# Sums of g's blocks on VectorE instead of GpSimd from the second chunk on

### What does this kernel compute?

```python
attn = sm_attn(q_d, k_d, v_d) repeated 4x + banded attention(q, k, v)   # 4 x 8 heads x 576 x 64
x = attn as (2304 tokens, 512)
h = max(x @ w1, x @ w2, x @ w3)        # 512 -> 768
y = h @ w_out                          # 768 -> 512
h2 = y @ w_in                          # 512 -> 2048
g = maximum(0.01 * h2, h2)
out = g @ w_out2                       # 2048 -> 512
```

### What does the change do?

For pairs 8 to 23 the four sums are VectorE's. The first three stand at the end of a pair's program, behind the last addition, one low part and, where it is not late, one read of an output chain; the fourth stands in the next pair's program ahead of the low parts of blocks 1 and 4. The sums of these pairs count on a semaphore of their own. Pairs 0 to 7 stay on GpSimd.

```diff
--- before.py
+++ after.py
@@ -587,6 +587,7 @@
         piece_sums = sem("piece_sums")
         piece_split = sem("piece_split")
         t_sums = sem("t_sums")
+        t_sums_late = sem("t_sums_late")
         x2_split_pool = sem("x2_split_pool")
         sums_apart = sem("sums_apart")
         fourth_out = sem("fourth_out")
@@ -823,7 +824,11 @@
 
             if n in (0, 1, 5):
                 return g_raw_ready, 4 * quad + {0: 1, 5: 2, 1: 4}[n]
-            return t_sums, 4 * quad + {4: 1, 3: 2, 2: 3, 6: 4}[n]
+            return sums_made(quad, {4: 1, 3: 2, 2: 3, 6: 4}[n])
+
+        def sums_made(quad, i):
+
+            return (t_sums, 4 * quad + i) if quad < NQ else (t_sums_late, 4 * (quad - NQ) + i)
 
         def x2_count(c, n):
 
@@ -1193,7 +1198,8 @@
                     tokens_low(c, NP - 2)
                     tokens_low(c, NP - 1)
                     first_difference(c - 1)
-                token_sums(quad)
+                if c == 0:
+                    token_sums(quad)
                 if c and q == 0:
                     fourth_output(c - 1)
                 if c == 0 and q + 2 < NQ:
@@ -2175,7 +2181,7 @@
                 dve.wait_ge(l1_done, NP * quad + n)
                 if quad >= 2:
 
-                    dve.wait_ge(t_sums, 4 * (quad - 1))
+                    dve.wait_ge(*sums_made(quad - 2, 4))
                     dve.wait_ge(g_split, NP * (quad - 1))
                 elif quad == 1:
                     dve.wait_ge(mlp_done, NG)
@@ -2185,6 +2191,22 @@
                 dve.wait_ge(g_hi_ready, NP * quad + G_ORDER.index(n) + 1)
                 nc.vector.tensor_tensor(g_tile(1, quad, n), g_source(quad, n), g_tile(0, quad, n).bitcast(F32),
                                         ALU.subtract).then_inc(g_split, 1)
+
+            def token_sums(quad):
+
+                y00, y11, y01, _ = g_raw[quad % 2]
+                dve.wait_ge(g_raw_ready, 4 * quad + 3)
+                dve.wait_ge(g_split, NP * quad)
+                nc.vector.tensor_tensor(t_raw[:, 0], y11, y01, ALU.subtract).then_inc(t_sums_late, 1)
+                nc.vector.tensor_tensor(t_raw[:, 1], y01, y00, ALU.subtract).then_inc(t_sums_late, 1)
+                dve.wait_ge(*sums_made(quad, 1))
+                nc.vector.tensor_tensor(t_raw[:, 2], t_raw[:, 0], y00, ALU.add).then_inc(t_sums_late, 1)
+
+            def fourth_sum(quad):
+
+                dve.wait_ge(g_raw_ready, 4 * quad + 4)
+                dve.wait_ge(*sums_made(quad, 3))
+                nc.vector.tensor_tensor(t_raw[:, 3], g_raw[quad % 2][3], t_raw[:, 2], ALU.subtract).then_inc(t_sums_late, 1)
 
             def read_chain(quad, i):
 
@@ -2256,6 +2278,8 @@
                     second_difference(c - 1)
                     output_part(c - 1)
                 if quad:
+                    if quad > NQ:
+                        fourth_sum(quad - 1)
                     g_low(quad - 1, 1)
                     g_low(quad - 1, 4)
                 if after:
@@ -2306,7 +2330,10 @@
                     output_base(c - 1)
                 if quad and not after and not late_read(quad - 1):
                     read_chain(quad - 1, 3)
+                if c:
+                    token_sums(quad)
             last = NQT - 1
+            fourth_sum(last)
             g_low(last, 1)
             g_low(last, 4)
             g_low(last, 3)
```

### Where does the old version spend its time?

How to read it: one execution, slowest core, us unless ns; L and a number is a source line. 1 busy time by engine, 2 the same in 40 slices (tenths; PEclk the granted TensorE clock), 3 DMA queues, 4 the chain that set the end, 5 groups by cost and what they waited for, 6 DMA issues and landing times.

```text
span 747.8 us, 14947 instructions
## 1 busy us (share of the span) xinstructions
PE 726.6 (97%) x5724; PEld 689.9 (92%) x5724; DVE 575.2 (77%) x862; ACT 377.8 (51%) x868; POOL 310.8 (42%) x347
## 2 busy tenths in 40 slices
PE   9999999999999999999999999999999999999995
PEld 7898988888888889999999999998999998999994
DVE  6876898878666573766949899999777799766767
ACT  4675655754354433433556565654544564455441
POOL 3888334233304353441246466455322445242233
PEclk9999999999999999999999999999999999999999
DMA  8553877765635223212585967688876676867722
GB/s 284 191 200 108 241 218 217 211 221 164 189 113 156 87 84 107 85 58 85 177 305 228 388 239 300 279 350 300 342 269 242 232 275 250 314 228 273 282 104 85
DMA packets 81910, 158.52 MB, mean 212 GB/s; under 512 B 7824, under 2 KB 68240, under 8 KB 75696
## 3 DMA queue, kind: packets, MB, share of 16 engines
q1 hardware_dynamic: 81840, 157.57, 60.2%
HBM read 118.75 MB, written 38.80 MB: 211 GB/s over the span
## 4 chain that ended last, share of the span: by engine, by line
PE 77%; DVE 8%; issue 2%; ACT 1%; DMA 0%; POOL 0%; DVEq 0%; SPq 0%; ACTq 0%
PE mlp_ps L1377 8%; PE mlp_ps L1529 8%; PE mlp_ps L1379 8%; PE mlp_ps L1378 7%; PE mlp_ps L1530 7%; PE mlp_ps L1531 7%; PE att_ps L1559 4%; PE att_ps L1560 4%; PE att_ps L1561 4%; PE mlp_ps L1559 3%; PE mlp_ps L1560 3%; PE mlp_ps L1561 3%; PE att_ps L1449 2%; PE att_ps L1450 2%; PE att_ps L1451 2%
## 5 line engine op out<-in xcount | busy, mean ns | idle before, releaser
L1377 PE MATMUL mlp_ps<-x_hi,wa_lo 128*128 128x288 f32 (+1 forms) x288 | 100.9, 350 | 0.1
L1379 PE MATMUL mlp_ps<-x_hi,wa_hi 128*128 128x288 f32 (+1 forms) x288 | 97.2, 338 | 0.0
L1378 PE MATMUL mlp_ps<-x_lo,wa_hi 128*128 128x288 f32 (+1 forms) x288 | 97.1, 337 | 0.0
L2186 DVE TENSOR_TENSOR h_last_b<-wa_raw,h_last_a 128x384 fp32r<-128x384 f32 x72 | 72.5, 1023 | 1.4 <-ACT h_last_a L1846 0.7
L1559 PE MATMUL att_ps<-h_last_a,wa_hi 128*128 128x384 f32 x192 | 64.4, 335 | 1.1 <-DVE wo_plain L2239 0.6
L1561 PE MATMUL att_ps<-h_last_a,wa_hi 128*128 128x384 f32 x192 | 64.2, 334 | 0.0
L1560 PE MATMUL att_ps<-h_last_b,wa_hi 128*128 128x384 f32 x192 | 64.1, 334 | 0.0
L1846 ACT ACTIVATE h_last_a<-wa_raw 128x384 fp32r<-128x384 f32 x96 | 48.6, 520 | 21.3 <-POOL wa_raw L1157 10.4
L1377 PEld LDWEIGHTS mlp_ps<-x_hi,wa_lo 128*128 128x128 f32 x288 | 54.0, 188 | 5.5 <-DVE x_raw L2007 0.3
L1379 PEld LDWEIGHTS mlp_ps<-x_hi,wa_hi 128*128 128x128 f32 x288 | 54.1, 188 | 4.3
L1378 PEld LDWEIGHTS mlp_ps<-x_lo,wa_hi 128*128 128x128 f32 x288 | 54.1, 188 | 4.1
(11 more groups left out here) (243 smaller groups left out, 2328.9 us busy)
## 6 DMA issues: line engine op xcount, KB each, us to landing
wa_hi<-w_scratch SPq DMA_DIRECT2D x24, 1792.0 KB, 9.3
u_even<-u_scratch SPq DMA_DIRECT2D x8, 1792.0 KB, 7.4
u_odd<-u_scratch SPq DMA_DIRECT2D x8, 1792.0 KB, 7.2
kq_in<-in_kq_whole SPq DMA_DIRECT2D x12, 608.0 KB, 5.4
w_scratch<-piece_hi SPq DMA_DIRECT2D x16, 448.0 KB, 3.8
w_scratch<-piece_lo SPq DMA_DIRECT2D x16, 448.0 KB, 4.2
u_scratch<-u_even SPq DMA_DIRECT2D x4, 1792.0 KB, 8.5
u_scratch<-u_odd SPq DMA_DIRECT2D x4, 1792.0 KB, 9.6
```

Source lines behind the costliest of these rows:

```text
L1377: nc.tensor.matmul(ps, wlo, xhi, start=(n == 0), stop=False)
L1378: nc.tensor.matmul(ps, whi, xlo, start=False, stop=False)
L1379: last = nc.tensor.matmul(ps, whi, xhi, start=False, stop=(n == len(pairs) - 1))
L2186: nc.vector.tensor_tensor(g_tile(1, quad, n), g_source(quad, n), g_tile(0, quad, n).bitcast(F32), ALU.subtract).then_inc(g_split, 1)
```

### How fast was the old version?

| | us |
|---|---|
| median of 3 runs | 751.87 |
| profiled execution | 749.58 |
| its span | 747.8 |
| TensorE busy in the span | 726.6 (97%) |
| VectorE busy | 575.2 (77%) |
| ScalarE busy | 377.8 (51%) |
| GpSimd busy | 310.8 (42%) |

### What was expected?

TensorE was taken to bound pairs 8 to 23, busy all 40 us at full clock between 520 and 560 us. Boundaries +1.0 and the end -1.4 on 751.87 gave 751.5 us, range 749.0 to 754.0.

### What happened to the run time?

The kernel needs nearly the same time, 0.34% more.

The kernel became slower: 753.12 us (median of 22 runs, of before 750.32 us in the same comparison), ratio 1.0034 with a 95% interval of 1.0025 to 1.0043, or +1.9 to +3.2 us. One run of each kernel took 1010 us, in a slow state (mean granted TensorE clock 0.655 in the changed kernel's), and is not in the ratio. The profiled execution took 755.18 us, the longest of the others, and its span is 752.9 us, of which only a part is the change's: its first product of the second layer starts at 380.71 us, that of the kernel before at 378.41 us. In the twelve profiles of this study that start lies anywhere from 377.7 to 380.7 us, where no kernel differs from another yet. From that product to the end it is 752.9 - 380.71 = 372.2 us against 747.8 - 378.41 = 369.4 us, +2.8 us, which agrees with the ratio.

The account below looks back on a forecast made before the run.

Parts of the forecast that it names:

- Steady pairs: Pairs away from chunk boundaries: sums earlier, next addition within 0.5 us of its place, TensorE unmoved, 14 pairs times 0.
- the relief of the low parts: Steady pairs: two low parts beside GpSimd sums take 2.66 us together, one without them 0.55, so about 1.5 us return.
- two boundaries times about 0.5 us: At chunk starts, with VectorE busy 39.40 of 40 us, +0.7 us per pair may enter TensorE's wait: +1 us in all.
- the net load of a pair: VectorE in each of 16 pairs: 2.2 us of sums added, about 1.5 us returned by low parts, net +0.7 us.
- the end and its like: Kernel's end: last sums about 2 us sooner, reads move up; 1 us counted as won, but -1.4 in the sum.
- the 1.2 us wait of the last product: TensorE's longest wait after 480 us, at the very end; of it and its like 1 us was counted as won.
- The way to slower that I named: Boundaries: VectorE held up by an activation awaited in order; 4 x 2.2, about 8 us less slack, some 756 us; no chance given.

### Why was the prediction wrong?

The forecast was 751.5 us against 751.87, a hair faster. The kernel came out slower, by 2.6 us in the ratio (1.0034). The direction did not hold. That the absolute time, 753.12 us, lay inside the range of 749.0 to 754.0 is luck: the range is five us wide, and the sum starts from 751.87 us, a median of three runs of which one was the 1010 us run, while 22 runs put the kernel before at 750.32 us.

**The main cause.** The second layer works in three chunks, and at each of the two boundaries between them VectorE runs one operation after the other without a pause. There the three sums were put into its program ahead of the second difference of the finished chunk, for which a product of TensorE waits. They delay it by 3.04 us at the first boundary, and TensorE stands still for 2.05 us there and 1.52 us at the second one, where it had not waited for that operation at all. With the sums of the two pairs that open a chunk alone back on GpSimd, the other 14 still on VectorE, the ratio to the kernel before was 0.9989; with only these two on VectorE it was 1.0073; and with the sums of all 16 on VectorE but the second difference and the output part behind it ahead of them it was 0.9998.

**Steady pairs: right for TensorE.** I counted 14 pairs times nothing, as VectorE has room there. TensorE is busy for 40 of 40 us in the stretches from 520 to 600 and from 640 to 680 us, as before; VectorE has 2.65 us more in 40 us from 520 on (2.75 pairs of 14.57 us), about 1.0 us per pair where I estimated 0.7. I had read the relief of the low parts from the costlier of two alternating pairs: two low parts took 2.66 us there, 1.84 us in the pair in front, and take 1.21 us undisturbed, so 1.5 us return in one pair and 0.6 us in the other.

**The step that failed: two boundaries times about 0.5 us.** The prediction put the boundaries at +1 us in all. I saw that VectorE was busy for 39.40 of 40 us there, and then carried only the net load of a pair, +0.7 us, into the path. But the net is an average over a pair. What TensorE waits for is one operation, and that one sits behind the new sums and in front of the low parts that pay them back. The question was what stands behind the new operations in VectorE's program, and the diff answers it: the second difference comes at the start of the next pair. TensorE's lost time (late starts of matmuls, summed from the traces) grew from 2.8 to 4.4 us at the first boundary and from 2.2 to 3.2 us at the second, 2.6 us instead of 1.0.

**A term that was missing.** One of the sums took 2.19 us instead of 0.55, since GpSimd's output of the finished chunk (2.08 us) ran beside it. I had used exactly this slowing as a gain, for the low parts beside the GpSimd sums, and did not ask which other GpSimd operations the moved sums would land beside. It is 1.6 of the 3.04 us. With that GpSimd operation put later the sum took 0.55 us and the wait at the first boundary fell from 2.05 to 0.41 us, but the ratio only to 1.0023 (1.0012 to 1.0034): the operation then slowed a low part to 1.75 us, and TensorE waited 1.14 us for the output behind that. Here the cost moved to another operation of a full engine instead of going away.

**The gain was over-counted.** I took 1.4 us for the end and its like in the sum, although the text counts 1 us as won; no row stands behind the other 0.4. The end gained 0.4 us (lost time 2.4 before, 2.0 after), in the wait before an output product (0.65 to 0.21 us); the 1.2 us wait of the last product that I had counted as won stayed at 1.27 us. Winning it alone would probably have been worth nothing. With the differences and the first output put ahead at the boundaries, a kernel with that wait cut to 0.10 us had a ratio of 0.9996 and one without the cut 0.9988, within the intervals: VectorE's last seven operations run back to back in the kernel without the cut, and the last of them end behind TensorE's last product. With its sum difference there undisturbed by GpSimd (0.96 instead of 1.83 us) the second layer was 1.0 us shorter in the trace, which the timed runs do not resolve (0.9987 against 0.9988). A real gain that I had not placed was at the entry to the second boundary: the low parts of the pair in front no longer run beside GpSimd's sums, and a 0.87 us loss of TensorE shrank to under 0.1 us. It is contained in the 3.2 us.

**The way to slower that I named** had the right place and the wrong form. No activation held VectorE up; the order of VectorE's own operations did. Its sum doesn't come out either: 4 x 2.2 us is 8.8 us, which added to 751.87 gives about 760 us and not 756.

**The slowed sum.** The sum with both inputs in SBUF took 2.19 us instead of 0.55 beside a GpSimd operation of 2.08 us, and ended 0.4 us behind it. The difference with one input in PSUM took 0.94 us, unchanged, beside a GpSimd operation of 1.85 us. The Trainium skill, page SBUF — State Buffer, section "SBUF: two separate sides", states that VectorE and GpSimd share a port pair as an exclusive lock, taken by a VectorE operation with two SBUF inputs against a GpSimd operation that reads SBUF, with the loser fully blocked. The trace agrees.

**TensorE's clock as a rival cause.** In the one profile of the changed kernel TensorE's granted clock fell for a while after the first boundary's wait. It makes the loss larger, but it is not the loss. Of the 21 timed runs of the changed kernel that took under 1010 us, 15 have a mean granted clock of 0.995 or less, and of 85 runs of the kernel before in the later comparisons 27; so the clock falls more often with the change, though where in these runs it fell is not on record. Among the runs at 0.996 or more the changed kernel lies at 751.9 us (6 runs) and the kernel before at 749.4 to 749.7 us (58 runs, in three comparisons), still 2.2 to 2.5 us apart. At such clocks the kernel with the two boundary pairs back on GpSimd lies at 749.0 us (9 runs) and the one with the differences ahead of the sums at 749.4 us (10 runs), so both give the loss back at like clock.

**What stays open.** The kernel with only the boundary pairs' sums on VectorE was timed at 4.1 to 7.0 us over the kernel before, and its trace shows 3.7. Its one run at a mean clock of 0.997 was 3.2 us over, so the rest is found in the runs with a lower clock; why that falls so often in this kernel isn't known. Nor is it known what decides whether TensorE waits 0.3 to 0.6 us for a DMA before the first boundary, as in six of twelve profiles.

### What carries over to other kernels?

When an operation is moved to an in-order engine, find the first operation behind it that another engine waits for, in every stretch with an order of its own; a per-iteration balance does not show it. Then list what runs on the engine left behind at that moment, as two operations that hamper each other may have been moved side by side. Here the move alone gave 1.0034. With the order put right as well it was a small gain: with the sums of pairs 7 to 23 on VectorE, the second difference and the output part ahead of the three sums, the first output and the low part of block 1 ahead of the fourth, and the end of the program relieved of GpSimd's slowing, the ratio was 0.997 (0.9959 to 0.998). Leaving out the two pairs that open a chunk gave 0.9989 (0.9977 to 1.0001) with no other edit.

### What did the runs show of the hardware?

In the second layer of the twelve traces, VectorE's `tensor_tensor` on 128x384 with both operands in SBUF took 0.54 to 0.56 us alone. Beside a GpSimd operation the same took up to 2.21 us, and hardly more than alone where the two met only for a moment. With one operand in PSUM it stayed at 0.54 to 0.56 us (0.94 to 0.96 us on 128x768), alone or beside GpSimd.

TensorE's granted clock fell at the first boundary of the changed kernel. The stretch from 510 to 520 us:

```profile
510.00:520.00 10.00, 7.95 (x37) 7.33 (x36) 9.97 (x15) 3.85 (x8) 2.08 (x1) 0.83 0.73 271
```

The clock is 0.83 over it: after the wait of 2.05 us a handful of matmuls ran at full clock (2.4 GHz), then ten at the lower level (1.2 GHz), nine of them 0.52 us or more instead of 0.33, and mostly 0.32 us apart instead of 0.17, about 1.6 us in all. Part of that probably lay under a wait that TensorE would have had anyway: at the second boundary, with the clock at 1.00, it waited 0.91 us for the first output, and so it did at the first boundary of the kernel with only the boundary pairs on VectorE, where the clock did not fall; here it did not. The same fall was seen in the kernel with the new orders and all sums on GpSimd, after a wait of 1.51 us, and not in the one with only the boundary pairs on VectorE, after one of 2.06 us.

Most of the scatter ahead of the second layer is a fall of the same clock near 75 us, where all kernels are still the same. The stretch from 70 to 80 us, of the kernel before and of the changed one:

```profile
70.00:80.00 10.00, 8.68 (x82) 7.99 (x86) 7.09 (x13) 4.57 (x13) 5.82 (x10) 1.00 0.38 114
70.00:80.00 10.00, 8.67 (x68) 8.16 (x69) 7.03 (x13) 3.74 (x10) 5.87 (x10) 0.83 0.26 82
```

Five of the twelve profiles have that fall, and their second layer begins at 379.8 to 380.7 us; in the seven without it, it begins at 377.7 to 378.9 us.
